# Routing the first expert layer in two passes, the first one inside the attention stage, with the first weights loaded from ScalarE's queue

## The chip, the cores and the metric

The kernel runs on one core of one Trainium2 chip. The metric is device time in microseconds (us), the lower the better. Engines are named as in the profile: PE is TensorE (PEld its weight loads), DVE is VectorE, ACT is ScalarE, POOL is GpSimd and SP is SyncE. Everything is one program with one launch.

## The reference

Three stages follow one another. The first is a linear attention with a complex decay per channel; its output, 3072 tokens of 384 numbers, goes through two mixture-of-experts layers that pick one of eight experts for each token.

```python
# attention: q, k, v, a are (4, 8, 768, 48)
for t in range(S):
    new_re = ar * S_re - ai * S_im
    new_im = ar * S_im + ai * S_re
    S_re, S_im = (new_re + kv, new_im)
    y[:, :, t] = np.einsum('bhd,bhde->bhe', q[:, :, t], S_re)
# layer one (layer two adds modality_bias[modality_id] to the logits)
logits = x @ w_gate
expert_idx = np.argmax(logits, axis=1)
for e in range(E):
    mask = expert_idx == e
    h = np.maximum(x[mask] @ w1[e], 0.0)      # w1: 384 x 1024
    ye = h @ w2[e]                            # w2: 1024 x 384
    out[mask] = gate_w[mask, None] * ye
```

Counted on the reference's inputs, layer one sends 354, 406, 392, 388, 370, 421, 338 and 403 tokens to experts 0 to 7. Among its first 2048 tokens the counts are 237, 262, 265, 261, 247, 295, 204 and 277.

## The kernel before

**Attention.** `attention_stage` goes over N = 12 tiles of 256 tokens, each in two halves of 128. All engines have their instructions written out in the order in which they run. In the loop over m, PE adds the tile's states (`add_states`), multiplies queries with keys (`score`, four times), turns the next tile's hats (`turns`), answers (`answer`, twice) and turns each answer back (`turn_back`), which also gives the logits of layer one. DVE does, for a tile, `update`, `copy_x(m - 1, 1)`, four `mask`s and `copy_x(m, 0)`; `copy_x` moves 128 tokens out of PSUM and reduces their logits. PE may write a score bank again only when `mask` has freed it; there are two such banks. ACT copies the turned hats (`copy_hats`) and answers (`copy_y`). SP loads inputs and stores x.

**Routing of layer one.** Behind attention stands a block of its own, `first_route`: it sorts all 24 groups of 128 tokens (T = 24) into slots. A slot is 128 rows that belong to one expert. DVE finds the largest logit (`choose`), the gate (`gates`) and each token's place (`spread`, with counts that PE makes in `count_chosen`), makes one-hot tiles (`hots`), PE multiplies them into a table (`fill`, two matmuls in the records for each group of tokens), and DVE writes the order of experts (`order`) and the lists of tokens (`lists`). SP loads the ids and the weights of experts 0 and 1 meanwhile.

**Expert layers.** `expert_layers` runs slot after slot. For each, POOL gathers 128 rows of x with an indirect DMA three slots ahead, PE transposes them (L1607), makes the hidden product (L1619, 48 matmul records) and the output product (L1628, 16 records), and DVE scales the result by the gate (L1519). In layer one DVE also makes the logits of layer two (L1525, eight instructions a slot). The output product of slot n waits until DVE has drained slot n - 2. Two weight buffers hold two experts; SP loads the next expert into a buffer when the last slot of the expert that holds it is done (`load`). Each load is two DMAs of 1.5 MB. Layer one has 29 slots in use, layer two 25.

**Two passes for layer two.** Layer two is routed already in two passes: tokens of the first 22 slots of layer one are counted at slot 24 (only whole slots of 128 are made from them), the remaining tokens at the start of layer two. So the `Route` class knows both: `whole=True` in `spread` keeps only whole slots. The instructions run at fixed slots by `hook(L, n)`.

Of the kernel before, what the change touches and what calls it, by code (L numbers as in the profile page):

```python
# [13 lines left out]
P = 128  # L14
# [42 lines left out]
def attention_stage(nc, q, k, v, a_re, a_im, w_gate, x_dram, const):  # L57
# [48 lines left out]
    with ExitStack() as ctx:  # L106
        t_ = Tools(nc, ctx, "at_")
        re = t_.sb("re", [P, RING, H, 2, D])
        im = t_.sb("im", [P, RING, H, 2, D])
        q_sb = t_.sb("q", [P, RING, H, 2, D])  # L110
        k_sb = t_.sb("k", [P, RING, H, 2, D])
        wa = t_.sb("wa", [P, 2, H, 2, D])
        wb = t_.sb("wb", [P, 2, H, 2, D])
        ls = t_.sb("ls", [P, 2, H, 2, D])
        q_hat = t_.sb("q_hat", [P, RING, H, 2, 2, D])
        k_hat = t_.sb("k_hat", [P, RING, H, 2, 2, D])
        tot_l = t_.sb("tot_l", [P, 2, H, 2, D])
        tot_t = t_.sb("tot_t", [P, RING, H, D])
# [75 lines left out]
        logit_made = t_.sem("logit_made")  # L194

# [6 lines left out]
        with nc.Block() as block:  # L202
# [184 lines left out]
            def _(act):  # L387
# [110 lines left out]
                for m in range(N):  # L498
# [23 lines left out]
                    if b:  # L522
                        nc.scalar.preload_act_table_set("natural_log_exp_and_others")
                    if m == 0:
                        each((decay_of,), SECOND)

            @block.vector
            def _(dve):
# [140 lines left out]

                each((clip, make_decay, make_tangent, exponents, add_turn, phases, round_off, keep_part, make_abs),  # L670
# [5 lines left out]
                for m in range(N):  # L676
# [13 lines left out]
                    for half in range(2):  # L690
# [7 lines left out]
                dve.wait_ge(rest, REST)  # L698
                nc.vector.tensor_scalar(const["token"][HALF:P], const["token"][HALF:P], 1.0 - P, None,
                                        ALU.add).then_inc(moved, 1)  # L700
                dve.wait_ge(moved, 6)

            @block.tensor
            def _(pe):
# [122 lines left out]
                for m in range(N):  # L827
# [17 lines left out]
                turn_back(N - 1, 1)  # L845


class Route:
# [4 lines left out]
    def __init__(self, nc, t_, const, logit, token, nslot, ps_r, ps_t):  # L853
        self.nc, self.const, self.logit, self.token, self.NSLOT = nc, const, logit, token, nslot
        self.ps_r, self.ps_t = ps_r, ps_t
# [9 lines left out]
        self.in_tile = t_.sb("in_tile", [P, E, T])  # L865
        self.going = t_.sb("going", [P, E, T])
        self.upto = t_.sb("upto", [P, E, T])
# [9 lines left out]
        self.row_hot = t_.sb("row_hot", [P, T, P])  # L877
        self.slot_hot = t_.sb("slot_hot", [P, T, 3, NS])
# [6 lines left out]
        self.hit = t_.sb("hit", [1, 2 * E, E])  # L885
        self.hit_v = t_.sb("hit_v", [1, 2 * E, E])
# [7 lines left out]
        self.ended = t_.sb("ended", [1, nslot, 2 * E])  # L894
        self.expert = t_.sb("expert", [1, nslot])
        self.made = t_.sem("made")
        self.chain = t_.sem("chain")
        self.less_top = t_.sem("less_top")
        self.exped = t_.sem("exped")
        self.chosen_ready = t_.sem("chosen_ready")  # L900
        self.ranked = t_.sem("ranked")
        self.slotted = t_.sem("slotted")
        self.scaled = t_.sem("scaled")
        self.hot = t_.sem("hot")
        self.tabled = t_.sem("tabled")
# [5 lines left out]
    def prepare(self, pool):  # L911

        self.nc.gpsimd.memset(self.going[:], 1.0).then_inc(self.made, 1)
        self.nc.gpsimd.memset(self.idx[:], self.BIG).then_inc(self.made, 1)
        pool.wait_ge(self.made, 2)
        self.nc.gpsimd.memset(self.going[:, :, 0:1], 0.0).then_inc(self.made, 1)

    def scale_token(self, pool, turn, cols):

# [10 lines left out]
    def count_chosen(self, pe, turn):  # L930
# [6 lines left out]
            .then_inc(self.ranked, 1)  # L937

    def fill(self, pe, turn, cols, hots_before):

        pe.wait_ge(self.scaled, 2 * turn)
        for n in range(cols):
            if n % self.CHUNK == 0:
# [792 lines left out]
```

## Time and profile before

| | us |
|---|---|
| median of 3 runs | 976.63 (975.61 to 978.94) |
| the profiled execution's own time | 971.24 |
| its span in the trace | 969.6 |
| PE busy in the span | 860.1 (89%) |
| DVE, ACT, POOL busy | 434.9, 296.6, 303.6 |

A profile is one execution; its span is the time from the first to the last recorded instruction. Views that follow give the start of each group of instructions in us from the span's start, how long it was busy, the engine, the source line, and in brackets the engine's idle time before it with what ended that. Attention lies before 307 us in that trace, layer one from 343 to 667, layer two behind it.

### The profile page before, as it was taken

What the parts mean: (1) busy time and instruction counts of PE and PEld (TensorE: products, weight loads), DVE (VectorE), ACT (ScalarE), POOL (GpSimd) and SP (SyncE); (2) the same over time, 40 slices, a digit from 0 to 9 for tenths busy, and PEclk for the clock granted to TensorE, in tenths of its full rate; (3) what the DMA queues carried; (4) which work ended last, traced back from release to release, by engine and by line L of the source; (5) the groups of instructions that cost most, each with busy time, mean ns of one, the idle gap of its engine ahead of it and who ended that gap; (6) DMA issues with size and microseconds to landing.
All of it is one profiled execution on the core that took longest, in us unless ns stands there. A gap on an engine that the chain in (4) does not pass through costs nothing.

```text
span 969.6 us, 17506 instructions
## 1 busy us (share of the span) xinstructions
PE 860.1 (89%) x6096; PEld 711.5 (73%) x6097; DVE 434.9 (45%) x1075; ACT 296.6 (31%) x472; POOL 303.6 (31%) x338
## 2 busy tenths in 40 slices
PE   1469999989995389999999999996999999999995
PEld 0248788888895377788778887784888887788773
DVE  7679486785934733344334544864180000000000
ACT  6957696877441011111111111111110111111110
POOL 6564736446100123223222322142102222222221
PEclk9869999998998679999999999998999999999998
DMA  9243554723222773241404414045001141014320
GB/s 285 41 128 98 126 124 115 188 51 82 46 63 49 281 258 129 83 156 41 163 32 154 169 40 161 17 143 210 18 18 51 34 172 41 32 32 170 104 97 22
DMA packets 124704, 102.41 MB, mean 106 GB/s; under 512 B 94892, under 2 KB 114388, under 8 KB 124496
## 3 DMA queue, kind: packets, MB, share of 16 engines
q1 hardware_dynamic: 117392, 80.27, 27.5%
q0 software_dynamic: 7232, 21.05, 6.6%
q8 instruction: 53, 0.87, 0.4%
q14 instruction: 27, 0.22, 0.1%
HBM read 82.42 MB, written 20.05 MB: 106 GB/s over the span
## 4 chain that ended last, share of the span: by engine, by line
PE 62%; issue 1%; DMA 1%; POOL 0%; DVE 0%; ACT 0%; POOLq 0%
PE e_ps_h L1619 30%; PE e_ps_y L1628 29%; PE e_ps_x L1607 2%; PE e_ps_t L945 1%; DMA e_x<-x_dram,e_of 1%; POOL out_dram L1433 0%; DVE e_y L1519 0%; ACT e_x_t L1468 0%; PE e_ps_r L935 0%; PE e_ps_r L936 0%; POOL e_of L1414 0%; POOLq L1344 0%; POOLq L1431 0%; POOLq L1411 0%; POOLq L1417 0%
## 5 line engine op out<-in xcount | busy, mean ns | idle before, releaser
L1619 PE MATMUL e_ps_h<-e_x_t,all_w 128*128 128x128 f32 x2592 | 302.3, 277 | 4.1 <-issue 4.1
L1619 PEld LDWEIGHTS e_ps_h<-e_x_t,all_w 128*128 128x128 f32 x2592 | 297.6, 194 | 4.9 <-issue 4.9
L1628 PE MATMUL e_ps_y<-all_w,e_h 128*128 128x384 f32 x864 | 287.6, 486 | 0.0
L1628 PEld LDWEIGHTS e_ps_y<-all_w,e_h 128*128 128x128 f32 x864 | 160.0, 190 | 100.2
L1519 DVE TENSOR_SCALAR e_y<-e_ps_y,all_t_gate 128x384 f32<-128x384 f32 x54 | 33.4, 618 | 397.3 <-PE e_ps_y L1628 394.3
L1479 ACT ACTIVATE e_h<-e_ps_h 128x512 f32<-128x512 f32 x108 | 64.5, 598 | 241.0 <-PE e_ps_h L1619 241.0
L1468 ACT COPY e_x_t<-e_ps_x 128x384 f32<-128x384 f32 x56 | 26.8, 479 | 308.5 <-PE e_ps_x L1607 308.5
L1525 DVE SCALAR_TENSOR_TENSOR e_terms<-e_y,e_wg 128x384 f32<-128x384 f32 x232 | 113.5, 553 | 1.4
L1433 POOL DMA_INDIRECT x_dram<-e_y,e_to x29 | 34.1, 1175 | 196.0 <-DVE e_y L1519 185.7
L1433 POOL DMA_INDIRECT out_dram<-e_y,e_to x25 | 25.5, 1021 | 196.5 <-DVE e_y L1519 194.8
L1418 POOL DMA_INDIRECT e_x<-x_dram,e_of x59 | 63.2, 1072 | 48.5 <-POOL e_of L1414 48.5
L731 PE MATMUL at_ps_s<-at_q_t,at_k_t 96*128 96x128 f32 x384 | 52.0, 280 | 6.0 <-DVE at_scores L606 3.8
L731 PEld LDWEIGHTS at_ps_s<-at_q_t,at_k_t 96*128 96x128 f32 x384 | 47.3, 194 | 7.9 <-issue 6.6
L1607 PEld LDWEIGHTS e_ps_x<-all_ident,e_x 128*128 128x128 f32 x168 | 22.2, 146 | 32.4 <-issue 15.1
L753 PE MATMUL at_ps_s<-at_tot_l,at_suffix 128*128 128x384 f32 x24 | 13.1, 636 | 36.7 <-POOL at_tot_l L301 36.6
L1607 PE MATMUL e_ps_x<-all_ident,e_x 128*128 128x128 f32 x168 | 29.0, 284 | 15.9 <-DMA e_x<-x_dram,e_of 10.8
L790 PE MATMUL at_ps_y<-at_scores,at_vs 128*64 128x128 f32 x384 | 36.8, 278 | 3.9 <-issue 3.9
L459 ACT COPY at_k_t<-at_ps_t 96x512 f32<-96x512 f32 x48 | 27.9, 581 | 39.6 <-PE at_ps_t L744 39.6
L287 POOL TENSOR_TENSOR at_wb<-at_wb,at_re 128x768 f32<-128x768 f32 x12 | 24.3, 2047 | 46.2 <-ACT at_wb L403 46.2
L719 PE MATMUL at_ps_u<-at_vb,at_k_hat 128*96 128x96 f32 x384 | 37.6, 260 | 0.0
L719 PEld LDWEIGHTS at_ps_u<-at_vb,at_k_hat 128*96 128x96 f32 x384 | 36.5, 176 | 0.0
L301 POOL TENSOR_TENSOR at_tot_l<-at_ls 128x768 f32<-128x768 f32 x12 | 31.4, 2637 | 14.7 <-DVE at_ls L538 14.7
(231 smaller groups left out, 990.9 us busy)
## 6 DMA issues: line engine op xcount, KB each, us to landing
all_w<-in_moe_w_dram SPq DMA_DIRECT2D x26, 1536.0 KB, 10.2
at_re<-in_a_re_dram SPq DMA_DIRECT2D x12, 384.0 KB, 3.9
at_im<-in_a_im_dram SPq DMA_DIRECT2D x12, 384.0 KB, 4.7
at_q<-in_q_dram SPq DMA_DIRECT2D x12, 384.0 KB, 4.9
at_k<-in_k_dram SPq DMA_DIRECT2D x12, 384.0 KB, 5.2
at_vb<-in_v_dram SPq DMA_DIRECT2D x24, 192.0 KB, 3.5
at_vs<-in_v_dram SPq DMA_DIRECT2D x48, 96.0 KB, 3.1
x_dram<-at_x SPq DMA_DIRECT2D x48, 96.0 KB, 2.2
```

Source lines behind the costliest of these rows:

```text
L301: nc.gpsimd.tensor_tensor(tot_l[:, n % 2], both[0], both[1], ALU.add).then_inc(tot_made, 1)
L719: last = nc.tensor.matmul(ps_u[0:R, at:at + R], k_hat[:, r, h, j].rearrange("p z d -> p (z d)"), vb[:, n % 2, :, h, j * D:(j + 1) * D], st ...
L731: last = nc.tensor.matmul(ps_s[i % 2][:, h * P:(h + 1) * P], k_t[:, n % 2, half * HP + h, at], q_t[:, n % 2, half * HP + h, at], start=Tru ...
L790: last = nc.tensor.matmul(ps_y[h % 2 * HALF:(h % 2 + 1) * HALF, pair * P:(pair + 1) * P], vs[:, n % 2, c, h], scores[:, c, h], start=True, ...
L1418: pool.indirect_dma_start(x[L][:, j], None, x_dram[L], bass.IndirectOffsetOnAxis(ap=of[L][:, j:j + 1], axis=0), bounds_check=bound).then_i ...
L1433: pool.indirect_dma_start(x_dram[L + 1], bass.IndirectOffsetOnAxis(ap=to[L][:, j:j + 1], axis=0), y[L][:, j], None, bounds_check=bound, oo ...
L1479: nc.scalar.activation(h[:, b * FB:(b + 1) * FB].rearrange("p c t -> p (c t)"), ps_h[b][:], ACT.Relu).then_inc(h_act, 1)
L1519: nc.vector.tensor_scalar(y[L][:, j], ps_y[j % 2][:, 0:DO], tab(L, n)["gate"][:, bass.ds(n, 1)], None, ALU.mult).then_inc(y_ready, 1)
L1525: last = nc.vector.scalar_tensor_tensor(out=terms[:, k], in0=y[L][:, j], scalar=1.0, in1=wg[:, k], op0=ALU.mult, op1=ALU.mult, accum_out=e ...
L1607: last = nc.tensor.transpose(ps_x[j % 2][:, c * P:(c + 1) * P], x[L][:, j, c * P:(c + 1) * P], const["ident"][:])
L1619: last = nc.tensor.matmul(ps_h[f // FB][:, f % FB * P:(f % FB + 1) * P], w1_sb[:, b, c, f * P:(f + 1) * P], x_t[:, j % 2, c], start=(c == ...
L1628: last = nc.tensor.matmul(ps_y[j % 2][:, 0:DO], h[:, f], w2_sb[:, b, f], start=(f == 0), stop=(f == FC - 1))
```

## The change

- Layer one is routed in two passes. The first counts tokens of 16 groups (8 tiles, `SOON = 16`) and runs inside attention: `choose` at the end of tile 9 (`m == N - 3`), `gates`, `spread` and `make_code` at the end of tile 10, `hots` in tile 11, `order`, `fill` and `lists` at its end. The block `first_route` is gone.
- The second pass takes the other 8 groups. It runs by `hook(0, 0)`, `(0, 2)` and `(0, 5)` of layer one, and its slots follow in reversed order of experts. Every expert is taken up in both passes (`forced`), so layer one loads 16 experts' weights where it loaded 8. From the counts above, the first pass gives 1, 2, 2, 2, 1, 2, 1 and 2 whole slots for experts 0 to 7 (13), the second 2 slots for each of 7 to 0 (16).
- Layer one's first 8 slots (`WHOLE`) are written out, as layer two's were, and not run as a loop.
- The attention tiles that are dead by then (`ring`, `arena`) become the weight buffers and the routing tiles. So ACT issues the loads: at the end of tile 9 the ids and expert 0, at the end of tile 10 expert 1.

```diff
+                    if m == N - 3:
+                        act.wait_ge(cleared, 1)
+                        for j in range(2):
+                            act.dma_start(ids[j * HALF:(j + 1) * HALF], rows[j]).then_inc(ids_loaded, 16)
+                        act.wait_ge(hats, 40)
+                        first_expert(act, 0)
+                        route.exponent(act, 1, 0, route.spans[0])
+                    if m == N - 2:
+                        act.wait_ge(hats, 48)
+                        first_expert(act, 1)
...
+                    if m == N - 1:
+                        route.hots(dve, 1)
                     copy_x(m, 0)
                     each((exponents,), a[1:])
+                    if m == N - 3:
+                        clear_arena()
+                        route.prepare(dve, nc.vector)
+                        route.choose(dve, 0, route.spans[0], None, False)
+                    if m == N - 2:
+                        route.gates(dve, 1, 0, route.spans[0])
+                        route.spread(dve, 1, True, 0, *spare)
+                        make_code()
+                route.order(dve, table, 0)
                 copy_x(N - 1, 1)
...
+                route.lists(dve, 1, table, 0, cells, ready)
...
+                    if m == N - 2:
+                        pe.wait_ge(t_free, counts_in + 1)
+                        route.count_chosen(pe, 1, *spare)
                     turn_back(m, 0)
...
                 turn_back(N - 1, 1)
+                pe.wait_ge(t_free, cells_in + 1)
+                route.fill(pe, 1, cells)
...
+                for k in range(2, E):
+                    load_next(0, k, k, tables[0][0]["ends"][0:1, k - 2:k - 1])
+                sp.wait_ge(ready[0], 2)
...
+                for k in range(E, 2 * E):
+                    load_next(0, k, 2 * E - 1 - k, t0["ends"][0:1, k - 2:k - 1])
...
                 def hook(L, n):
+                    if (L, n) == (0, 0):
+                        first.choose(dve, first.spans[0], first.T, None, True)
+                    if (L, n) == (0, 2):
+                        first.gates(dve, 2, first.spans[0], first.T)
+                        first.spread(dve, 2, False, 1, within(first.T), over_all(first.T))
+                        first.hots(dve, 2)
+                        first.order(dve, tables[0][1], 1)
+                    if (L, n) == (0, 5):
+                        first.lists(dve, 2, tables[0][1], 1, cells, ready[0])
+                        biases(1, slice(WHOLE, NSLOT))
...
+                    if (L, n) == (0, 2):
+                        first.count_chosen(pe, 2, within(first.T), over_all(first.T))
+                    if (L, n) == (0, 5):
+                        first.fill(pe, 2, cells)
```

DVE, from the last instruction of tile 10's last mask to tile 11's masks, before (`at_ps_n` and `at_x` are `copy_x`, `at_mid` is `update`, `at_scores` is `mask`):

```order
L643 COPY at_x<-at_ps_n 128x384
L644 TENSOR_REDUCE all_logit<-at_ps_n 128x8
L623 TENSOR_TENSOR at_mid<-at_carry,at_ps_u 96x8x48
L643 COPY at_x<-at_ps_n 128x384
L644 TENSOR_REDUCE all_logit<-at_ps_n 128x8
L606 TENSOR_TENSOR at_scores<-at_ps_s,at_causal 128x512 x4
```

The end of the same stretch on DVE in the changed kernel (`all_arena` holds every routing tile), from the second-last instruction of `spread` on:

```order
L1112 TENSOR_SCALAR all_arena<-all_arena 128x16
L1114 CAST all_arena<-all_arena 128x2x16
L696 TENSOR_SCALAR all_token<-all_token 64x24
L700 SCALAR_TENSOR_TENSOR all_arena<-all_arena,all_token 128x24
L636 TENSOR_TENSOR at_mid<-at_carry,at_ps_u 96x8x48
L656 COPY at_x<-at_ps_n 128x384
L657 TENSOR_REDUCE all_logit<-at_ps_n 128x8
L619 TENSOR_TENSOR at_scores<-at_ps_s,at_causal 128x512 x4
L1122 TENSOR_TENSOR all_arena<-all_row,all_arena 128x16x32
L1127 TENSOR_TENSOR all_arena<-all_arena 128x16x32
L1130 TENSOR_TENSOR all_arena<-all_arena 128x16x32
L1135 TENSOR_TENSOR all_arena<-all_row,all_arena 128x1024 x2
```

So 26 routing instructions stand between `copy_x(10, 0)` and `update(11)`, and five behind the masks of tile 11.

PE from the last `turn_back` to the first slot, before:

```order
L805 MATMUL at_ps_n<-at_spread,at_y_t 128x104 x8
L202 UNCONDITIONAL_BRANCH
L1224 UNCONDITIONAL_BRANCH
L935 MATMUL r_ps_r<-r_chosen,all_before 128x192
L936 MATMUL r_ps_r<-r_chosen,all_ones 128x192
L945 MATMUL r_ps_t<-r_slot_hot,r_row_hot 128x96 x24
L1206 UNCONDITIONAL_BRANCH
L1597 UNCONDITIONAL_BRANCH
L1607 MATMUL e_ps_x<-all_ident,e_x 128x128 x3
```

and now:

```order
L848 MATMUL at_ps_n<-at_spread,at_y_t 128x104 x8
L1012 MATMUL at_ps_t<-all_arena 128x96 x16
L204 UNCONDITIONAL_BRANCH
L1662 UNCONDITIONAL_BRANCH
L1672 MATMUL e_ps_x<-all_ident,e_x 128x128 x3
```

The table product has 16 instructions for 24, and one block boundary is gone. The other 24 stand on PE between slots 4 and 5 of layer one:

```order
L1693 MATMUL e_ps_y<-all_ring,e_h 128x384 x8
L1705 UNCONDITIONAL_BRANCH
L1012 MATMUL e_ps_t<-e_slot_hot,e_row_hot 128x96 x24
L1350 TENSOR_LOAD all_arena
```

## Rows read from the trace of the kernel before

**Rows 1.** Windows, core 0: attention's end, the routing block, layer one's end.
```profile
250.00:307.00 57.00, 53.85 (x603) 50.55 (x601) 29.56 (x53) 21.39 (x36) 0.00 (x0) 1.00 0.24 56
307.00:343.00 36.00, 8.70 (x51) 8.20 (x51) 23.04 (x74) 1.65 (x2) 7.93 (x15) 0.62 0.69 237
560.00:660.00 100.00, 100.00 (x631) 80.84 (x630) 61.60 (x219) 14.71 (x27) 29.42 (x40) 1.00 0.29 102
```
**Rows 2.** Timeline, DVE, attention's last copy and the routing block's steps.
```profile
306.27 0.56 DVE L643 COPY at_x<-at_ps_n 128x384 f32<-128x384 f32 x1 [1.29 <-PE at_ps_n L805]
...
310.56 0.35 DVE L967 TENSOR_REDUCE r_top<-all_logit 128x24 f32<-128x192 f32 x1 [3.43 <-POOL r_going L916]
...
312.87 0.34 DVE L995 TENSOR_REDUCE r_gate<-r_numer 128x24 f32<-128x192 f32 x1
...
319.52 0.96 DVE L1054 TENSOR_TENSOR r_slot_hot<-all_row,r_part 128x768 f32<-128x768 f32 x1
...
326.11 0.07 DVE L1084 MEMSET r_used<- 1x8 f32 x1
...
335.13 0.18 DVE L1162 TENSOR_SCALAR all_t_modality<-r_code_i 128x31 int32<-128x31 int32 x1
```
**Rows 3.** Timeline, PE, first instructions of layer one.
```profile
342.96 0.90 PE L1607 MATMUL e_ps_x<-all_ident,e_x 128*128 128x128 f32 x3 [10.77 <-DMA e_x<-x_dram,e_of]
...
345.20 7.87 PE L1619 MATMUL e_ps_h<-e_x_t,all_w 128*128 128x128 f32 x48
```
**Rows 4.** Timeline, DVE, attention tiles 10 and 11.
```profile
278.24 0.55 DVE L623 TENSOR_TENSOR at_mid<-at_carry,at_ps_u 96x384 f32<-96x384 f32 x1 [2.06 <-PE at_ps_u L719]
...
293.92 0.55 DVE L623 TENSOR_TENSOR at_mid<-at_carry,at_ps_u 96x384 f32<-96x384 f32 x1 [2.07 <-PE at_ps_u L719]
...
295.73 0.69 DVE L606 TENSOR_TENSOR at_scores<-at_ps_s,at_causal 128x512 f32<-128x512 f32 x1 [0.26 <-PE at_ps_s L731]
...
304.32 0.56 DVE L643 COPY at_x<-at_ps_n 128x384 f32<-128x384 f32 x1 [5.00 <-PE at_ps_n L805]
```
**Rows 5.** Timeline, PE, attention tiles 10 and 11.
```profile
290.13 1.04 PE L805 MATMUL at_ps_n<-at_spread,at_y_t 112*128 112x104 f32 x8
...
294.62 3.98 PE L731 MATMUL at_ps_s<-at_q_t,at_k_t 96*128 96x128 f32 x32
298.52 0.44 PE L790 MATMUL at_ps_y<-at_scores,at_vs 128*64 128x128 f32 x4
```
**Rows 6.** Timeline, two slots of layer one and the second half of a load.
```profile
369.25 5.52 PE L1619 MATMUL e_ps_h<-e_x_t,all_w 128*128 128x128 f32 x48
...
380.10 5.52 PE L1619 MATMUL e_ps_h<-e_x_t,all_w 128*128 128x128 f32 x48
...
380.79 0.43 SPq L1192 DMA_DIRECT2D all_w<-in_moe_w_dram  x1
```
**Rows 7.** One line's view, L1192: issue to landing of its 11 DMAs.
```profile
L1192 SPq DMA_DIRECT2D all_w<-in_moe_w_dram x11: 408/434/1377, 380.8 to 914.9; - x11
...
DMA to landing us min/median/max: 10.2/11.2/12.8
```
**Rows 8.** Timeline, the routing pass of layer two inside layer one.
```profile
607.84 0.49 PE L1607 MATMUL e_ps_x<-all_ident,e_x 128*128 128x128 f32 x3
...
629.54 5.05 PE L945 MATMUL e_ps_t<-r_slot_hot,r_row_hot 128*128 128x96 f32 x44
...
612.52 0.33 DVE L995 TENSOR_REDUCE r_gate<-r_numer 128x22 f32<-128x176 f32 x1
...
630.70 0.18 DVE L1139 TENSOR_TENSOR all_t_expert<-r_expert,r_over 1x31 int32<-1x31 f32 x1
632.30 0.62 DVE L1519 TENSOR_SCALAR e_y<-e_ps_y,all_t_gate 128x384 f32<-128x384 f32 x1 [1.42 <-issue]
```
**Rows 9.** Windows: start of layer two; slot 22 of layer one.
```profile
674.00:678.00 4.00, 0.40 (x2) 0.43 (x3) 0.81 (x4) 0.03 (x1) 0.00 (x0) 0.50 0.98 368
590.00:594.00 4.00, 4.00 (x24) 3.07 (x24) 3.07 (x12) 0.60 (x1) 1.27 (x2) 1.00 1.03 402
```
**Rows 10.** Timeline, PE, first transposes of layer two.
```profile
671.86 1.66 PE L1607 MATMUL e_ps_x<-all_ident,e_x 128*128 128x128 f32 x6 [4.72 <-issue]
```

More of the change, by code:

```diff
@@ L997, in gates, with spread @@
         self.then(dve, nc.vector.reciprocal(self.gate[:, a:b], self.gate[:, a:b]))
-    def spread(self, dve, turn, whole, g):
-        nc, E, T = self.nc, self.E, self.T
-        W = T * E
+    def spread(self, dve, turn, whole, g, within, over):
+        nc, E, T = self.nc, self.E, self.spans[g]
+        in_tile, upto = self.fit(self.in_tile_all, T), self.fit(self.upto_all, T)
+        rank = self.rank[:, 0:T]
         tiles, end = self.tiles[:, g], self.end[:, g]
@@ L1071, in hots, with order @@
                                     ALU.is_equal).then_inc(self.hot, 1)
-    def order(self, dve, table, g, alone):
+    def order(self, dve, table, g):
         nc, E, NSLOT = self.nc, self.E, self.NSLOT
@@ L1112, in order @@
-        self.then(dve, nc.vector.tensor_copy(table["list"][:], self.listed[:, g]))
-        self.then(dve, nc.vector.tensor_copy(table["ends"][:], self.ends[:, g]))
-        if g or alone:
+            self.then(dve, nc.vector.tensor_tensor_scan(self.nth[:, g], self.const["ones_f"][0:1, 0:E], used, 0.0,
+                                                        ALU.mult, ALU.add))
+            if g:
+                self.then(dve, nc.vector.tensor_tensor(self.nth[:, 1], self.nth[:, 1],
+                                                       self.nth[:, 0, E - 1:E].to_broadcast([1, E]), ALU.add))
+                self.then(dve, nc.vector.tensor_scalar(self.codes[:], row[0:1, 0:E], -1.0, float(both - 1), ALU.mult, ALU.add))
+            else:
+                self.then(dve, nc.vector.tensor_scalar(self.codes[:], row[0:1, 0:E], float(E), None, ALU.add))
@@ new lines, in order @@
+            self.then(dve, nc.vector.tensor_tensor(self.nth_b[:], self.nth[:, g], used, ALU.subtract))
+            self.then(dve, nc.vector.tensor_tensor(self.hit[:], each_v(self.nth_b[:], both),
+                                                   row[0:1, 0:both].unsqueeze(2).to_broadcast([1, both, E]),
+                                                   ALU.is_equal))
+            self.then(dve, nc.vector.tensor_tensor(self.hit[:], self.hit[:], each_v(used, both), ALU.mult))
+            for to, values in ((self.listed, self.codes[:]), (self.ends, end)):
+                self.then(dve, nc.vector.tensor_tensor(self.hit_v[:], self.hit[:], each_v(values, both), ALU.mult))
+                self.then(dve, nc.vector.tensor_reduce(to[:, g], self.hit_v[:], AX_X, ALU.add))
@@ L1115, in order @@
+            self.then(dve, nc.vector.tensor_copy(table["list"][:], self.listed[:, g]))
+        upto = E if self.forced and not g else both
+        self.then(dve, nc.vector.tensor_copy(table["ends"][:, 0:upto], self.ends[:, g, 0:upto]))
+        if g:
             self.then(dve, nc.vector.tensor_reduce(self.last[:], self.ends[:, g].rearrange("o (k b) -> o b k", b=2),
@@ L1139, in order, with lists @@
         self.then(dve, nc.vector.tensor_tensor(table["expert"][:], self.expert[:], self.over[:], ALU.add))
-    def lists(self, dve, turn, table, g, alone, ready):
+    def lists(self, dve, turn, table, g, cells, ready):
         nc, NS, NSLOT = self.nc, self.NS, self.NSLOT
@@ L1394, in _ @@
                          int(k > 1))
[L1395 removed]
+                sp.wait_ge(ready[1], 2)
                 for k in range(2 * E):
```

461 lines of the change are left out of this document (236 added, 225 removed).

## The prediction

> **What bounds the kernel now.** I read the windows view first, then the timelines of the stretches where PE is not busy. In the windows [rows 1] the first busy figure is PE's: 53.85 of 57 us at attention's end, 100 of 100 late in layer one, but 8.70 of 36 between them. So PE sets the time on both sides, and between them lies a hole in which the routing block runs on DVE. Its columns also show the granted clock: 1.00 (2.4 GHz) in attention, 0.62 in the hole. The timelines [rows 2, 3] give the hole's anatomy: attention's last copy starts at 306.27, routing starts at 310.56 and writes its last list at 335.13, the first gathered rows let PE start transposing at 342.96 and the first product at 345.20. From the last list to the first product is 345.20 - 335.31 = 9.9 us (block end, a copy of indices, gather, transpose, copy). From the last attention copy to the first product: 38.9 us.
>
> **The change part by part.** All positions below are on the old trace's clock; the question is when the first product of layer one starts (345.20 now), and what the layer then loses.
>
> (a) *End of tile 9.* DVE gets six memsets and the seven instructions of `choose`. The same `choose` took 312.87 - 310.56 = 2.3 us for 24 groups [rows 2]; for 16 I take 1.9, and 0.8 for the memsets: 2.7 us. DVE is idle 2.06 us there anyway, waiting for PE's states [rows 4]; behind it come three state instructions and the masks. So `update(10)` is late by some 0.7 us, and of that PE sees about 0.4, since its score banks are not yet wanted. ACT issues four DMAs in that gap; I cost that at nothing more. If its cover were gone it would be up to 1 us.
>
> (b) *End of tile 10.* PE counts before `turn_back(10, 0)`, and must first wait for ACT's copy of a hat: 0.8 us (the turn back starts at 290.13 [rows 5]). Then DVE does 26 instructions before `update(11)`. Gates and spread took 319.52 - 312.87 = 6.65 us [rows 2] for 24 groups. The wide ones shrink with 16 groups (-0.7), two more belong to whole slots (+0.6) and two make the code (+0.45): 7.0 us. Two microseconds of that fit into the idle time before `update(11)`, 2.07 [rows 4]. What stands behind: `update(11)`, a copy, and the mask of the first score. I walk it: turn back done 291.9 + delays (0.4 + 0.3) and copy_x(10, 0) over at 292.9, routing until 299.9, update to 300.5, copy_x(10, 1) to 301.2, first mask to 301.9 instead of 295.73 + 0.69 = 296.42. PE runs two scores (to about 297.6, half of the 3.98 in [rows 5] plus delays), then has no free bank and waits 4 us for that mask. Then two scores and a mask alternate at 0.9 us: the first `answer(11, 0)`, 298.52 now [rows 5], starts at 303.8, that is 5.3 us late.
>
> (c) *Clock.* PE idle for 4 us may lose its clock. Between the layers PE was idle 4.72 us and its next six transposes took 1.66 us [rows 10], at granted clock 0.50 by the window behind [rows 9]. The first slot's 48 products took 7.87 us after the hole and take 5.52 in steady state [rows 3, 6], a cold price of 2.3 us. Bounds 0 and 2.3; the idle time here is a little shorter than that one, and I take 1.5.
>
> (d) *Tile 11.* Five instructions of `hots` stand behind the masks. The old block's five took 326.11 - 319.52 = 6.6 us for 24 groups; two thirds is 4.4, and the third slot tile, which POOL made then, adds 0.7: 5.1 us. DVE was idle 5.00 us exactly there, before 304.32 [rows 4], and that gap moves along with (b). Cost nothing; without that cover 5.1. `order` (eight small instructions, some 2.2 us) lies beside PE's table product.
>
> (e) *The new tail.* From `answer(11, 0)` to the last copy's start is 306.27 - 298.52 = 7.75 us. So PE ends attention at 303.8 + 7.75 + 1.5 = 313.0. The table product has 32 records where 44 took 5.05 - 0.2 = 4.9 us at full clock [rows 8], 0.11 each: 3.5 us, to 316.6. DVE's lists take the 1.6 us that they take now: 318.2. Then the same 9.9 us: the first product of layer one at 328.1. Against 345.20 that is **-17.1 us**. Bounds: without the cold price and with a DVE a microsecond faster -19.6; with (b) two microseconds longer and the full cold price, and the table product at half clock (+1.9), -12.4.
>
> (f) *Second pass in layer one.* DVE gets gates, spread, hots and order at slot 2, choose at slot 0 and lists at slot 5. The trace has the same thing at slot 24 of layer one for layer two: PE began slot 24 at 607.6, DVE worked from 612.52 to 630.88 and drained slot 24 at 632.30 + 0.62 = 632.9 [rows 8], 25.3 us behind that slot's start. At slot 2 nearly the same 18 us stand (fewer columns in spread, 24 groups for 22 in hots). Slot n's drain is wanted by the output product of slot n + 2, at 21.7 + 5.7 = 27.4 us after slot n's start, so there is a margin of 2 us: hidden. PE itself pays for 48 table records at 0.11 = 5.3 us between slots 4 and 5, and 0.2 for the counts. POOL waits for the lists before it gathers slot 8; they come about 42 us behind slot 2's start, slot 8's rows are wanted at slot 7 (59 us): hidden. **+5.5 us.** The number of slots stays 29 (13 + 16), since whole slots cut nothing from an expert's last one.
>
> (g) *Weights.* Layer one now loads 14 experts for 6 in its own time. A slot lasts 380.10 - 369.25 = 10.85 us [rows 6]. The product at 380.10 starts 0.3 us behind its slot's start, so a load's second DMA, at 380.79, is issued 1.0 us behind the end of the slot that frees the buffer and lands 10.2 / 11.2 / 12.8 us later (lowest, median, highest) [rows 6, 7], so weights are there 12.2 us behind (11.2 to 13.8). Where the other buffer's expert has two slots they are wanted after 22.0 us: hidden. Two experts with one slot, 4 and 6, leave 10.85 + 0.3 = 11.2 us to the load of the next (5 and 7): a stall of 1.0 us each, at most 2.6. I take **+1.8 us**, bounds 0 and 5.2. The first two experts load during attention, long before 328.
>
> Sum: -17.1 + 5.5 + 1.8 = **-9.8 us**. Against the profile's own 971.24 that gives 961.4; the median of the runs is 5.4 higher than that execution, and I subtract from it: 976.63 - 9.8 = **966.8**.
>
> **The rivals.**
>
> *More of the routing is hidden.* If PE keeps its clock, DVE's pieces are the short ones and weights come in time: -19.6 + 5.5 = -14.1, time 962.5. Part of the same mechanism.
>
> *Gain eaten by weights.* For: 50 MB in layer one instead of 25, and gathers, scatters and the 4.6 MB blank on the same engines. Against: the eleven loads timed in [rows 7] already ran beside gathers. If loads took 18 us, the one-slot windows would cost 8 us each and nothing else: -17.1 + 5.5 + 16 = +4; at 14 us, 3.8 each and -4. About the middle, within 0.3% of before.
>
> *Code that is jumped to arrives late* (the other side). At layer two's start PE waits 4.72 us for nothing but issue [rows 10], and then again: busy 0.40 of the 4 us to 678 while DMA engines are 0.98 busy with a weight load [rows 9]. Some 3.6 us for a jump under a load. The written-out slots jump over one of two copies of the products, and four loads start within the first eight slots: 4 x 3.6 = 14.4, giving +4.6 and 981.2. It decides from 3.5 such stalls on (-9.8 + 3.6 x 3.5 = +2.8). Against: slot 22 was written out too, took the same kind of branch, a load was issued at its start, and PE was busy 4.00 of 4.00 at a DMA share of 1.03 [rows 9]. The Trainium skill has the rule (Runtime: NRT & Kernel Launch, Instruction fetch mechanics): fetching is sequential, and a taken branch out of the window forces a DMA before anything goes on. By that rule alone unrolled slots with branches would be the worse form; the start of layer two agrees, slot 22 doesn't.
>
> *The change does not do what it says*: routing in attention only moves the hole. It would need DVE to lengthen attention by 22 us; (a), (b) and (d) add 15 in all, half of it in idle time. It gets 0.01, taken out of the slower side's 0.10.
>
> **How the numbers follow.** The forecast with its own bounds (faster by 5 to 15) has 0.68, the well hidden case 0.10; weights that come late 0.12; late code, with the last rival, 0.10. A measurement of this kernel tells about 0.3%, 2.9 us, from no change. Faster: 0.68 + 0.10, same 0.12, slower 0.10. The likeliest gives 966.8. Its own terms span -19.6 + 5.5 = -14.1 to -12.4 + 5.5 + 5.2 = -1.7; the range goes from 962 (976.63 - 14.6) to 975, which leaves out the slower case.
>
> **What would show it.** The first product of layer one near 328 us in the new trace; PE idle about 4 us in tile 11 before the third score, ended by DVE's mask; answers from about 304; DVE's `hots` ending just as `copy_x(11, 0)` can start; a table product of some 5.3 us between slots 4 and 5 without waits of PE on DVE's drain around it; two gaps of about 1 us before the products of slots 8 and 11; nothing new from slot 13 on. The prediction is wrong if PE shows "issue" gaps of microseconds at slots under a load, if the gap in tile 11 is 8 us or more, or if the two-slot experts wait for weights too.

## The result, and the profile after

The changed kernel takes 962.92 us (median of four runs, 956.69 to 963.43); beside it the kernel before took 976.12 us (974.15 to 978.94). The ratio is 0.9848, 95% interval 0.9800 to 0.9896, about 14.8 us faster (the two medians alone are 13.2 us apart). An unchanged copy gave 0.9847 (0.9807 to 0.9888). The forecast was 966.8, a gain of 9.8: the sign held and so did the mechanism between attention and layer one, but by the ratio the gain was half as large again. The range of 962 to 975 stands for a gain of 1.6 to 14.6 us; 14.8 lies just outside it.

The profiled execution after has a span of 961.7 us. Its page reads, PE, clock and DMA in 40 slices, then the queues of DMA traffic (packets, MB, share of 16 engines):

```profile
PE   0469998989798599999999999998999999999994
...
PEclk9877999999899799999999999998999999999998
DMA  9243636632239484455644555535101141114320
...
q8 instruction: 61, 1.00, 0.4%
```

Slices 13 and 14 (288 to 337 us, digits 8 and 5) hold what is left of the hole between attention and layer one. The places of [rows 3] and [rows 5], now in the timeline of PE (start, duration, engine, line, operation, count, in brackets the idle time before and what ended it).

```profile
298.61 0.23 PE L1000 MATMUL at_ps_t<-all_arena,all_before 128*128 128x128 bf16 x1 [0.24 <-ACT at_k_t L461]
...
301.50 2.93 PE L762 MATMUL at_ps_u<-at_vb,at_k_hat 128*96 128x96 f32 x32 [1.68 <-issue]
...
309.16 2.02 PE L774 MATMUL at_ps_s<-at_q_t,at_k_t 96*128 96x128 f32 x16 [2.02 <-DVE at_scores L619]
311.11 0.44 PE L833 MATMUL at_ps_y<-at_scores,at_vs 128*64 128x128 f32 x4
...
318.65 3.73 PE L1012 MATMUL at_ps_t<-all_arena 128*128 128x96 f32 x32
331.82 1.85 PE L1672 MATMUL e_ps_x<-all_ident,e_x 128*128 128x128 f32 x6 [9.44 <-DMA e_x<-x_dram,e_of]
334.06 7.77 PE L1684 MATMUL e_ps_h<-e_x_t,all_ring 128*128 128x128 f32 x48 [0.38 <-issue]
```

The kernel before had this row for its table product:

```profile
324.03 8.16 PE L945 MATMUL r_ps_t<-r_slot_hot,r_row_hot 128*128 128x96 f32 x48 [10.53 <-DVE r_row_hot L1068]
```

The wait of 10.5 us for DVE's routing block is gone; what is left between attention and layer one is the table product and the way of the lists through the gather. The price shows in layer one: the second table product, and two waits for weights, at the slots 8 and 11.

```profile
390.39 5.49 PE L1012 MATMUL e_ps_t<-e_slot_hot,e_row_hot 128*128 128x96 f32 x48
...
429.37 5.62 PE L1684 MATMUL e_ps_h<-e_x_t,all_ring 128*128 128x128 f32 x48 [0.61 <-DMA all_ring<-in_moe_w_dram]
462.65 5.62 PE L1684 MATMUL e_ps_h<-e_x_t,all_ring 128*128 128x128 f32 x48 [0.47 <-DMA all_ring<-in_moe_w_dram]
```

And layer two begins otherwise than in [rows 10]. There the transposes were followed by a second wait of 4.08 us, on nothing that the profile shows, before the first product:

```profile
677.60 7.24 PE L1619 MATMUL e_ps_h<-e_x_t,all_w 128*128 128x128 f32 x48 [4.08 <-issue]
```

After:

```profile
667.32 1.84 PE L1672 MATMUL e_ps_x<-all_ident,e_x 128*128 128x128 f32 x6 [4.40 <-issue]
669.45 7.52 PE L1684 MATMUL e_ps_h<-e_x_t,all_ring 128*128 128x128 f32 x48 [0.28 <-issue]
```

The change does not touch what layer two computes. That wait became the question of the experiments.

**One ruler for all kernels.** Two marks of before and after can't be subtracted as they stand. DVE's `copy_x(9, 0)`, which runs before any of the change's work, stands at 275.52 in before and at 283.31 in after. So each trace is cut at four marks: A, start of `copy_x(9, 0)`; B, first product of layer one; C, end of layer one's last used slot (28); D, first product of layer two. All in us; the experiments are explained below.

```
kernel (profile)   A        A to B   B to C   C to D   D to end   span
before             275.52   69.68    321.94   10.46    292.00     969.6
e_before (copy)    280.92   69.69    321.14   10.30    293.25     975.3
after              283.31   50.75    328.86    6.53    292.25     961.7
g_after (copy)     275.25   54.06    327.79    6.46    292.34     955.9
e_static           283.39   69.94    320.82    6.15    291.80     972.1
e_late_load        280.76   69.74    321.13    7.68    292.89     972.2
e_pad64            278.26   73.41    320.79   10.36    292.98     975.8
e_pad128           275.70   83.00    322.01   13.19    292.30     986.2
e_dead64           280.90   69.81    321.12   10.28    293.29     975.4
e_dead128          279.81   69.85    320.90   12.00    292.34     974.9
e_dead192          283.10   69.83    320.86    7.04    291.57     972.4
g_dead128          277.01   50.81    327.50   10.70    292.98     959.0
f_early            282.35   49.70    327.77    6.68    292.00     958.5
f_shift            283.83   46.46    329.32    7.03    292.16     958.8
```

With the mean of two profiles on each side, the change moves A to B by 52.4 - 69.7 = -17.3, B to C by 328.3 - 321.5 = +6.8, C to D by 6.5 - 10.4 = -3.9, D to the end by -0.3: -14.7 in all, which is what the timed runs say (-14.8).

### The profile page after: what moved, and what is told of

The parts are those of the page before. It is cut to its first block, busy times and chain, and to the rows that moved or that the text cites. A ratio compares the mean times of both kernels' runs of the same rounds, so it can differ in the third digit from the quotient of the medians.

```text
span 961.7 us, 17453 instructions
## 1 busy us (share of the span) xinstructions
PE 865.3 (90%) x6130; PEld 716.2 (74%) x6131; DVE 449.0 (47%) x1133; ACT 295.3 (31%) x472; POOL 299.3 (31%) x334
## 4 chain that ended last, share of the span: by engine, by line
PE 61%; DMA 3%; issue 1%; POOL 0%; SPq 0%; DVE 0%; POOLq 0%
PE e_ps_h L1684 30%; PE e_ps_y L1693 28%; DMA all_ring<-in_moe_w_dram 2%; PE e_ps_x L1672 2%; PE e_ps_t L1012 2%; DMA e_x<-x_dram,e_of 1%; POOL out_dram L1473 0%; SPq L1248 0%; DVE e_y L1563 0%; PE e_ps_r L1001 0%; PE e_ps_r L1000 0%; POOL e_of L1454 0%; POOLq L1374 0%; SPq L1410 0%; POOLq L1471 0%
## 5 line engine op out<-in xcount | busy, mean ns | idle before, releaser
L1684 PE MATMUL e_ps_h<-e_x_t,all_ring 128*128 128x128 f32 x2592 | 302.7, 277 | 1.7 <-DMA all_ring<-in_moe_w_dram 1.1
L1684 PEld LDWEIGHTS e_ps_h<-e_x_t,all_ring 128*128 128x128 f32 x2592 | 297.5, 194 | 3.2 <-issue 3.2
L1693 PE MATMUL e_ps_y<-all_ring,e_h 128*128 128x384 f32 x864 | 287.6, 486 | 0.0
L1693 PEld LDWEIGHTS e_ps_y<-all_ring,e_h 128*128 128x128 f32 x864 | 160.0, 190 | 100.2
L1563 DVE TENSOR_SCALAR e_y<-e_ps_y,all_t1b_gate 128x384 f32<-128x384 f32 x17 | 10.5, 618 | 173.9 <-PE e_ps_y L1693 173.9
L1563 DVE TENSOR_SCALAR e_y<-e_ps_y,all_t0b_gate 128x384 f32<-128x384 f32 x21 | 13.0, 617 | 111.3 <-PE e_ps_y L1693 109.4
L796 PE MATMUL at_ps_s<-all_arena,at_suffix 128*128 128x384 f32 x24 | 13.1, 636 | 37.0 <-POOL all_arena L303 36.9
L461 ACT COPY at_k_t<-at_ps_t 96x512 f32<-96x512 f32 x48 | 27.8, 580 | 41.3 <-PE at_ps_t L787 41.3
L289 POOL TENSOR_TENSOR all_arena<-all_arena,all_ring 128x768 f32<-128x768 f32 x12 | 24.0, 2018 | 44.5 <-ACT all_arena L405 44.5
```

What stands on the lines that cost most here:

```text
L461: nc.scalar.copy(to[:, n % 2, f // 2 * 2:f // 2 * 2 + 2].rearrange("p h t -> p (h t)"), ps_t[i % 2][0:R, :]).then_inc(t_free, 1)
L1684: last = nc.tensor.matmul(ps_h[f // FB][:, f % FB * P:(f % FB + 1) * P], w1_sb[:, b, c, f * P:(f + 1) * P], x_t[:, j % 2, c], start=(c == ...
L1693: last = nc.tensor.matmul(ps_y[j % 2][:, 0:DO], h[:, f], w2_sb[:, b, f], start=(f == 0), stop=(f == FC - 1))
```

## The experiments

### Does the early part differ by the change?

`e_before` is an unchanged copy of before.

> An unchanged copy of the kernel before, for a second profile. The profiled execution of before reached attention's copy_x(9, 0) on DVE at 275.52 us, that of the changed kernel at 283.31, although nothing of the change has run by then. Theory 'spread' (attention's first nine tiles vary from execution to execution, with the clock that is granted around 83 to 98 us and DVE beside POOL around 250 us): this copy reaches that point anywhere between 275 and 285, and its own time moves with it. Theory 'layout' (the changed kernel's larger tables move buffers and slow the early tiles): this copy is at 275 to 277 again. In both the gap of some 3.6 us after the six transposes at layer two's start is there again, and the ratio is 1.00.

Ratio 1.0017 (0.9989 to 1.0044). It reached A at 280.92 where the same program had reached it at 275.52. The copy of after, `g_after`:

> An unchanged copy of the changed kernel, for a second profile. From copy_x(9, 0) to layer one's first product 50.7 +- 0.3 us, from there to slot 28's end 328.8, from there to layer two's first product 6.5, from there to the end 292.2: if these repeat, all that differs between executions lies ahead of copy_x(9, 0), in attention's early tiles. That point itself I expect anywhere between 275 and 285. Ratio 0.985 +- 0.003.

It reached A at 275.25, eight microseconds before the first profile of the same kernel. So A moves with the execution, between 275 and 284 in the 14 profiles, with both kernels at both ends. Two windows show where (busy time and, in brackets, the number of instructions of PE, PEld, DVE, ACT, POOL, then the granted clock, DMA share, GB/s); first after, then its copy:

```profile
82.00:98.00 16.00, 15.94 (x130) 15.61 (x131) 10.53 (x16) 10.29 (x16) 4.50 (x3) 0.68 0.57 144
243.00:257.00 14.00, 8.61 (x39) 5.99 (x38) 9.77 (x10) 1.03 (x3) 6.29 (x9) 0.76 0.13 22
```

```profile
82.00:98.00 16.00, 15.79 (x158) 15.47 (x159) 13.46 (x22) 13.04 (x21) 4.84 (x3) 0.89 0.55 140
243.00:257.00 14.00, 14.00 (x133) 11.89 (x134) 12.11 (x20) 6.05 (x11) 3.73 (x7) 1.00 0.07 16
```

In the first, PE has the lower clock for part of the stretch at 82 us and gets through 130 matmul records where the copy does 158. The profiled execution of before was the lucky one (clock 1.00 in both stretches), which fits its own time, 5 us under the timed median: its copy took 5.7 us longer (976.97 for 971.24), 5.4 of them ahead of A. The layout theory falls.

The part of my expectation for A to B missed: 54.06 and not 50.7. The reason is this row of the copy, for the second pair of scores of tile 11:

```profile
301.09 3.75 PE L774 MATMUL at_ps_s<-at_q_t,at_k_t 96*128 96x128 f32 x16 [2.48 <-DVE at_scores L619]
```

PE waited 2.48 us for DVE's mask and then took 3.75 us for the 16 products that took 2.02 in the first profile, where it had waited 2.02. The granted clock of 300 to 310 us is 0.66 in the copy, and most of the eight groups of answers behind took 0.64 us each where they take 0.39 at full clock:

```profile
300.00:310.00 10.00, 8.18 (x67) 7.77 (x69) 7.08 (x11) 0.58 (x1) 0.00 (x0) 0.66 0.16 49
```

The third score starts 25.84 us behind A here and 25.85 us in the first profile, so the longer wait itself costs nothing (PE had only arrived earlier); all of the 3.3 us lies behind it. The cold clock that the prediction feared in step (c) thus is there in one of two executions, and costs 3.3 us then.

### The gap at layer two's start: written-out slots, traffic, or place?

Two ideas first. `e_static` is before with the first eight slots of layer one written out, as the changed kernel has them, and nothing else.

```diff
-    STATIC = ((0, 20), (WHOLE, 24))
+    STATIC = ((WHOLE, 20), (WHOLE, 24))
```

> The kernel before with one edit: the first eight slots of layer one are written out too, as in the changed kernel, and nothing else moves. Theory 'where code stands' (the gap that PE had at layer two's start, 674 to 677.6 us, went because the written-out slots of layer one move layer two's instructions in memory): the gap is gone or under 1 us, time 3 to 4 us below before, ratio 0.996. Theory 'late code' (written-out slots with jumps cost stalls under loads): stalls of microseconds in slots 0 to 7, ratio above 1.005. Theory 'neither': gap stays at 3 to 4 us, ratio 1.000 +- 0.002.

Ratio 0.9951 (0.9931 to 0.9971), 970.84 us: 4.8 us faster than before, from a line that alters the form of the code in layer one alone. B to C did not grow (320.82 for 321.94 and 321.14), so the jumps under loads cost nothing here. The gap:

```profile
678.19 1.66 PE L1607 MATMUL e_ps_x<-all_ident,e_x 128*128 128x128 f32 x6 [4.04 <-issue]
680.30 7.10 PE L1619 MATMUL e_ps_h<-e_x_t,all_w 128*128 128x128 f32 x48 [0.45 <-issue]
```

`e_late_load` holds back layer two's second weight load until slot 0 is done, so that no load runs in the gap.

```diff
-                def load(L, table, k, held_by, held_layer):
+                def load(L, table, k, held_by, held_layer, late=False):
...
+                        if late:
+                            sp.wait_ge(slot_done, count(BASE[1], credit=2))
...
-                         int(k > 1))
+                         int(k > 1), late=(k == 1))
```

> The kernel before with one edit: the second weight load of layer two (the one whose buffer comes free at the layer's start) waits in addition until slot 0 of layer two is done, so that no weight load runs while PE begins that layer. Theory 'fetch under a load' (PE's instructions arrive late because the DMA engines are full of that load): the gap of 3.6 us after the six transposes goes, layer two's first product comes at 7 us behind layer one's last slot instead of 10.5, and the time falls by 3 to 4 us, ratio 0.996, unless the later load makes slot 1 or 2 wait for weights (a wait ended by DMA at all_ring, whose length I then subtract). Theory 'place of the code, not traffic': the gap stays at 3 to 4 us and the ratio is 1.000.

```profile
675.87 1.73 PE L1609 MATMUL e_ps_x<-all_ident,e_x 128*128 128x128 f32 x6 [4.25 <-issue]
679.31 8.14 PE L1621 MATMUL e_ps_h<-e_x_t,all_w 128*128 128x128 f32 x48 [1.71 <-issue]
```

The gap shrank from 4.08 to 1.71 and did not go: in between what the two theories said. Traffic makes it longer, but it is not all of the cause. The timed ratio, 0.9994 (0.9971 to 1.0017), can't tell a gain of 2.6 us from none.

The view of DMA traffic has a candidate. In the stretch from 673.5 to 677.6 us, that is in the gap of before (queue, packets, MB, share of 16 engines):

```profile
q1 hardware_dynamic: 894, 1.38, 89.6%
q0 software_dynamic: 121, 0.21, 13.5%
q8 instruction: 1, 0.02, 1.4%
```

There is one packet of queue 8, which carries instructions in blocks of 1.00 MB / 61 = 16 KB, beside a weight load that fills the engines. In after, between transposes and product (667.3 to 669.45), there is none:

```profile
q1 hardware_dynamic: 251, 0.80, 96.1%
q0 software_dynamic: 10, 0.04, 4.8%
```

In the 14 traces PE waited 1.7 to 5.3 us there where a q8 packet fell between the start of the transposes and the product, and 0.2 to 0.5 us where none did. This count alone proves little, since a product that does not wait ends the stretch early. The packet is in after too, at nearly the same place; the next stretch, 669.45 to 673 us, shows it:

```profile
q1 hardware_dynamic: 707, 1.10, 82.6%
q0 software_dynamic: 115, 0.30, 20.9%
q8 instruction: 1, 0.02, 1.7%
```

It starts 3.1 us behind the start of the transposes in before and 3.2 us in after. In the eight traces with the gap the product starts 2.6 to 3.2 us behind that packet's start; in the other six it starts 1.0 to 2.0 us ahead of the packet. So the theory: PE's next block of instructions is fetched there in every kernel, and whether the first product needs it depends on where the code stands. The written-out slots of layer one move layer two's code. To test the place without the slots, I only shifted the code. First with increments of an unused semaphore ahead of PE's work in the layers, 64 in `e_pad64` and 128 in `e_pad128`:

```diff
+                for _ in range(64):
+                    pe.sem_inc(pad, 1)
```

> The kernel before with 64 increments of an unused semaphore put ahead of PE's first instruction of the layers, nothing else: every later instruction of PE stands 64 places further on, and PE executes the 64 while it waits some 9 us for the first gathered rows. In the profiles so far the gap at layer two's start is 4.08, 4.08 and 1.71 us where a packet of PE's instruction queue falls between the six transposes and the first product, and 0.3 to 0.45 us where none does. Theory 'place alone decides': with 64 or with 128 places (one of the two at least) no packet falls there, the gap is under 1 us, and the time 3 to 4 us below before, ratio 0.996. Theory 'it was the written-out slots of layer one in themselves': the gap is 4 us in both, ratio 1.000.

> As the run with 64, with 128 increments. PE executes them in its wait for the first gathered rows; should they cost more than is hidden there, the first product of layer one comes late against attention's end and I subtract that. 'Place alone decides': the gap is gone in this one or in the one with 64, and a packet of PE's instruction queue falls between transposes and product exactly where the gap is. 'Not the place': 4 us in both.

Ratios 1.0038 (1.0013 to 1.0064) and 1.0129 (1.0096 to 1.0163). The filler cost far more than I had thought: A to B grew by 3.7 and 13.3 us, 0.15 us for each increment past the cover. With 64 the gap was 4.05, with 128 it was 5.34. Neither place was free of it, so "one of the two at least" missed; that it changed with the place (C to D 13.2 for 10.3) kept the theory alive, and did not refute the other one.

The same shift without its price: filler in a branch of slot 24 of layer one that is not taken here, of 64, 128 and 192 increments.

```diff
                 def unused(L, n, ahead):
+                    if (L, n) == (0, 24):
+                        for _ in range(64):
+                            pe.sem_inc(pad, 1)
```

> The kernel before with 64 increments of an unused semaphore inside the branch of PE's slot 24 of layer one that is taken only for an unused slot, so they are never executed here: PE jumps over them, and all its later instructions, layer two's among them, stand 64 places further on. This is the shift without its price (the executed ones cost 3.7 us for 64 and 13.3 us for 128 beyond what was hidden). Theory 'place': in at least one of the three shifts 64, 128 and 192 no packet of PE's instruction queue falls between layer two's six transposes and its first product, the gap there is under 1 us and the ratio 0.996; in the others 4 to 5.5 us and ratio 1.000 to 1.002. Rival 'not the place': 4 us in all three. The jump itself may bring a wait of up to 4 us at slot 24.

> As the run with 64 unexecuted places, with 128. With 128 executed ones the stretch from slot 28's end to layer two's first product was 13.2 us instead of 10.3; if the place alone made that, it is 13.2 here too, ratio 1.003. If the gap was made longer by something else, 10.3.

> As the run with 64 unexecuted places, with 192. 'Place': the gap of layer two's start is under 1 us in this one if it is not in the other two, ratio 0.996. 'Not the place': 4 us.

64: ratio 0.9994 (0.9964 to 1.0024), gap 4.05. 128: 0.9993 (0.9974 to 1.0012), gap 4.80, C to D 12.00, between the 13.2 and the 10.3 that were expected of the two theories. 192: **0.9948 (0.9920 to 0.9975)**, and the gap is gone:

```profile
678.70 1.70 PE L1608 MATMUL e_ps_x<-all_ident,e_x 128*128 128x128 f32 x6 [4.91 <-issue]
680.83 6.84 PE L1620 MATMUL e_ps_h<-e_x_t,all_w 128*128 128x128 f32 x48 [0.42 <-issue]
```

192 instructions that never run make the kernel before as fast as `e_static`. The product no longer waits for the block, whose packet comes behind the product's start (one in 680.8 to 685, none in 678.7 to 680.8), 4.1 us behind the start of the transposes. The counter-test puts the same filler, 128, into the changed kernel:

> The changed kernel with 128 unexecuted places in the same branch of slot 24. The changed kernel had 0.28 and 0.24 us ahead of layer two's first product. 'Place': the shift can bring back what the change had by luck removed: the gap is 4 us again and the ratio 0.989 instead of 0.985. If a packet does not happen to fall there, 6.5 us from slot 28's end to the first product as before and 0.985. 'The written-out slots themselves': always 6.5.

Ratio 0.9900 (0.9878 to 0.9923) for 0.9847 (0.9807 to 0.9888), and the gap is back, with C to D at 10.70 for 6.5. The two intervals just overlap, so this rests on the trace first:

```profile
660.14 1.66 PE L1673 MATMUL e_ps_x<-all_ident,e_x 128*128 128x128 f32 x6 [4.83 <-issue]
666.02 8.28 PE L1685 MATMUL e_ps_h<-e_x_t,all_ring 128*128 128x128 f32 x48 [4.21 <-issue]
```

The gap can be switched off in the kernel before and on in the changed one by moving code alone. That q8 is PE's own queue is inferred: the filler stood in PE's code alone, and q8's packets moved against PE's work with it. What stays open is the wait ahead of the transposes, 4.0 to 6.2 us in all 14 traces (4.72 in before, 4.40 in after), the longest two, 6.19 and 5.54, in `e_pad128` and `e_dead128`. A q8 packet starts 2.5 to 3.1 us before the transposes in each; no run tests whether the fetch makes this wait too.

The Trainium skill (Runtime: NRT & Kernel Launch, Instruction fetch mechanics) says that instructions are refilled in blocks of 16 KiB and that a taken branch out of the fetched window waits for a DMA. The packets' size and the waits at this jump agree with it. The prediction's rival, that written-out slots with branches would stall, found no case: after has no wait on "issue" from layer one's first product to slot 28's end.

### What holds attention's end

In after, DVE had 7 us of idle time in tile 10 before `copy_x(10, 0)`, while the routing work stood behind that copy.

```profile
299.86 0.56 DVE L656 COPY at_x<-at_ps_n 128x384 f32<-128x384 f32 x1 [7.03 <-PE at_ps_n L848]
```

`f_early` moves it forward, DVE's part (first piece added) to behind the last mask of tile 10, PE's counts (second piece) to behind `answer(10, 0)`; the same lines are taken out where they stood:

```diff
-        spare = [ps_t[counts_in % 2][:, 256 * i:256 * i + route.spans[0] * E] for i in range(2)]
+        spare = [ps_s[0][:, 256 * i:256 * i + route.spans[0] * E] for i in range(2)]
...
+                    if m == N - 2:
+                        route.gates(dve, 1, 0, route.spans[0])
+                        route.spread(dve, 1, True, 0, *spare)
+                        make_code()
...
+                    if m == N - 2:
+                        pe.wait_ge(s_free, s_turn["scores", m, 1, 1] + 1)
+                        route.count_chosen(pe, 1, *spare)
```

> The changed kernel with one edit: PE's counting of tile 8 and 9's choices comes behind answer(10, 0), into a score bank, and DVE's gates, spread and code come right behind the last mask of tile 10, where DVE had some 7 us with nothing to do before copy_x(10, 0), instead of behind that copy, where update(11) and the masks of tile 11 stood behind them. Theory of the prediction's step (b) (answer(11, 0) is 5 us late because update(11) stands behind the routing work): update(11) comes 4 to 5 us earlier, PE's wait of 2 us for the first masks of tile 11 goes, first product of layer one 4 us earlier, ratio to the kernel before about 0.981 (4 us below the changed kernel). Rival (attention's end is PE's own work, and the routing work only filled idle time): first product within 1 us of where it was, ratio 0.985. Rival on the other side: the bank that the counts take holds up a score, and tile 10 becomes 1 to 2 us longer, ratio 0.986 to 0.987.

Ratio 0.9821 (0.9773 to 0.9870). A to B is 49.70, only 1.05 us under the first profile of after, where the theory had 4. PE's wait for the first masks of tile 11 went, as expected: all 32 scores run in one piece. The routing work did vanish into the idle time (it ends at 299.86, just ahead of `copy_x(10, 0)`), but then `update(11)` waits 4.14 us for PE's states, and PE's row says why: it waited 1.76 and was slow on top, 4.53 us for what takes 2.88, at a granted clock of 0.66 from 300 to 305 us.

```profile
300.12 4.53 PE L762 MATMUL at_ps_u<-at_vb,at_k_hat 128*96 128x96 f32 x32 [1.76 <-issue]
...
304.68 0.55 DVE L636 TENSOR_TENSOR at_mid<-at_carry,at_ps_u 96x384 f32<-96x384 f32 x1 [4.14 <-PE at_ps_u L762]
```

After has the same wait in the same place (1.68, shown above), hidden there behind DVE. Ahead of these states the kernel waits for all six loads of tile 11's v, whose last four landed in a median of 11.2 us under the first expert's weights; first after, issues of 284 to 292 us (KB each, median us to landing):

```profile
at_vb<-in_v_dram SPq DMA_DIRECT2D x2, 192.0 KB, 4.5
at_vs<-in_v_dram SPq DMA_DIRECT2D x4, 96.0 KB, 11.2
```

`f_shift` is `f_early` with both experts' loads issued once v has landed.

```diff
-                        act.wait_ge(hats, 40)
-                        first_expert(act, 0)
...
+                        act.wait_ge(v_loaded[1], 576)
                         act.wait_ge(hats, 48)
+                        first_expert(act, 0)
                         first_expert(act, 1)
```

> f_early with one more edit: ScalarE issues both experts' loads at the end of tile 10's work, after tile 11's v has landed, instead of one at tile 9's end and one at tile 10's. In f_early PE's add_states(11) waited 1.76 us and then took 4.53 us for 2.9, while v's two last loads took about 11 us to land under the first expert's 3 MB. Theory 'the early weights hold up v': wait and stretch are gone, update(11) at 301.4 instead of 304.7 (against copy_x(9, 0) at 282.4), the first product of layer one 3.3 us earlier, ratio to the kernel before 0.9785 to 0.979. Rival 'update(11) is bound by something else': first product where it was, 0.982. Rival 'weights or gathered rows late': both loads in a row end about 23 us after 297.5, at 320, when the gathers begin; if they delay the gather or the second expert's first slot, a wait ended by the weights' load shows there and the gain shrinks or turns.

Ratio **0.9792 (0.9753 to 0.9831)**, 957.84 us. The same views in `f_shift`:

```profile
at_vb<-in_v_dram SPq DMA_DIRECT2D x2, 192.0 KB, 4.2
at_vs<-in_v_dram SPq DMA_DIRECT2D x4, 96.0 KB, 4.1
```

```profile
299.69 2.88 PE L762 MATMUL at_ps_u<-at_vb,at_k_hat 128*96 128x96 f32 x32
...
303.31 3.98 PE L774 MATMUL at_ps_s<-at_q_t,at_k_t 96*128 96x128 f32 x32
```

No wait and no stretch; A to B fell by 3.24, for 3.3 expected, so the early weights did hold up v. `answer(11, 0)` now comes 23.4 us behind A, where it was 23.0 in before and 27.8 in after. Some 1.7 us of the 3.24 were the lower clock, which followed the wait of 1.76 us in the profile of `f_early` and not the wait of 1.68 in after (2.93 us for the same 32 products), so that part may differ from execution to execution. The first 48 products of layer one show 8.17 us against 6.84 in `f_early`, with no wait for weights beside them and a granted clock of 0.67 from 329 to 339 us (0.82 from 331 to 341 in `f_early`); this returns 1.3 of the 3.24. Its ratio is the lowest here, but its interval overlaps those of `f_early` and of after, and its median is not below `f_early`'s 957.45. So the order of the three rests on the cuts (46.46 against 49.70, and 50.75 and 54.06, from A to B), not on the timed runs.

## Where the prediction held and where it failed

**(a), (b) End of tiles 9 and 10: right in kind.** `answer(11, 0)` came 311.11 - 283.31 = 27.8 us behind A where it was 23.0 before: 4.8 late for 5.3 forecast. PE's idle time ahead of the third score was 2.02 and 2.48, not 4: PE itself arrived later than I had it, since it waited 1.68 us ahead of `add_states(11)`, for v under the weight load, a collision that step (a) had costed at nothing ("ACT issues four DMAs in that gap"). In after it was hidden behind DVE; it sets the time once DVE's work is moved.

**(c) Cold clock: 1.5 taken, bounds 0 and 2.3.** It is 0 in one profile; in the other the lower clock cost 3.3 us, above the upper bound, as the answers behind the scores ran at the lower clock too. The middle was fair, the bound too low.

**(d) Hidden `hots`: held.** They end at 316.10, and `copy_x(11, 0)` follows at 316.91 with an idle time of 0.80 that PE ended.

**(e) New tail: -17.1 forecast, -18.9 and -15.6 found**, mean -17.3. That the mean meets the forecast so closely is partly luck: the two executions lie 3.3 us apart, and neither shows it. Table product 3.73 for 3.5, lists to first product 10.1 for 9.9.

**(f) Second pass: +5.5 forecast.** The table product took 5.49, and PE waited for DVE nowhere around it. **(g) Weights: +1.8 forecast, 1.1 found**, at the two slots named. Together with small rest +6.8 for +7.3.

**The step that failed is the sum's silence on layer two's start.** The prediction had the gap in hand, [rows 9, 10], and read it as the price of a jump under a load that the change might add elsewhere; it got a rival of +14.4. It did not ask whether the wait that is there would stay, though its own change moves every instruction behind it. The missing term is -3.9 us, and it put the gain outside the range. It is luck of the place, no merit of routing early: `g_dead128` is the same change with other code in front and has the wait. Without the term the cuts give -10.8 against the forecast -9.8. The rival with the price of +14.4, late code in the written-out slots, found no case; weights late by microseconds neither; and the last rival, that the hole only moves, is refuted by the A to B column.

## What to carry to other kernels

When a wait on nothing but issue follows a far jump, look at the instruction queue in the traffic around that stretch. If a packet lands just before the work goes on, the wait may belong to the place of the code: test it with filler that never runs. Here 192 such instructions removed the wait and 128 brought it back in the other kernel. So a change of a few microseconds needs this wait taken out of the comparison before it is credited to the idea. Loads that are put into a quiet stretch collide with the small ones that its next step needs; issue them when those have landed, and cut traces at marks common to both before subtracting.

## What the chip showed that was not expected

- Where the first product followed the fetch of one block, PE waited 4.05 to 5.34 us beside a weight load, and 1.71 us with no load beside it.
- An increment of a semaphore on PE cost 0.15 us each ((83.00 - 73.41) / 64).
- After an idle time of 2.02 us the granted clock stayed at 1.00 (2.4 GHz), after one of 2.48 us it fell (0.66 over the 10 us around); the same 16 products took 2.02 and 3.75 us. After 1.68 us it stayed (2.93 us for 32 products), after 1.76 us it fell (4.53 us).
- Four loads of 96 KB issued beside 3 MB of another queue's weights landed in a median of 11.2 us instead of 4.1.
- The same program reached the same instruction at 275.5 and at 280.9 us, or at 275.3 and 283.3. Why the early tiles differ (the clock at 83 to 98 us, PE's waits at 243 to 257 us) was not settled.
